# One expert weight's low halves made on GpSimd, and a logits addition made one head later

**Profiler page.** How to read it: one execution, slowest core, us unless ns; L and a number is a source line. 1 busy time by engine, 2 the same in 40 slices (tenths; PEclk the granted TensorE clock), 3 DMA queues, 4 the chain that set the end, 5 groups by cost and what they waited for, 6 DMA issues and landing times.

```text
span 1165.6 us, 22128 instructions
## 1 busy us (share of the span) xinstructions
PE 1112.2 (95%) x7821; PEld 931.7 (80%) x7821; DVE 757.0 (65%) x1710; ACT 537.6 (46%) x945; POOL 444.6 (38%) x335
## 2 busy tenths in 40 slices
PE   7999999999999999999968999999789999999996
PEld 6777677777777777777667999989679999999995
DVE  7667767876688767886236677767636556655541
ACT  3565555555555555555413444344234534444320
POOL 0666667678766786667710000000100000000100
PEclk9999999999999999999979999999989999999999
DMA  5262224233322332222267414184593463141100
GB/s 129 60 217 61 72 72 134 72 86 75 86 72 62 86 99 70 65 54 66 93 208 259 168 36 181 31 312 154 186 325 101 173 250 115 41 172 36 45 10 14
DMA packets 74398, 132.61 MB, mean 114 GB/s; under 512 B 11040, under 2 KB 29472, under 8 KB 74320
## 3 DMA queue, kind: packets, MB, share of 16 engines
q1 hardware_dynamic: 43424, 50.58, 16.5%
q10 hardware_dynamic: 26240, 69.22, 16.3%
q0 software_dynamic: 4656, 11.79, 2.9%
HBM read 106.12 MB, written 19.24 MB: 108 GB/s over the span
## 4 chain that ended last, share of the span: by engine, by line
PE 83%; DVE 9%; issue 2%; DMA 2%; ACT 1%; ACTq 1%; POOL 1%; DVEq 0%; SPq 0%; POOLq 0%
PE PS L723 20%; PE PS L574 11%; PE PS L491 8%; PE PS L557 8%; PE PS L544 8%; PE PS L558 6%; PE PS L740 6%; PE PS L736 6%; PE PS L737 6%; DVE W2L L1130 2%; DVE mx L1026 2%; PE PS L611 1%; PE PS L602 1%; PE PS L755 1%; PE PS L587 1%
## 5 line engine op out<-in xcount | busy, mean ns | idle before, releaser
L443 POOL TENSOR_TENSOR arena_a<-arena_a,arena_p 128x576 f32<-128x576 f32 x224 | 333.6, 1489 | 104.9 <-ACT arena_p L839 87.7
L1026 DVE TENSOR_REDUCE mx<-PS 128x1 f32<-128x384 f32 (+1 forms) x480 | 246.4, 550 | 110.4 <-PE PS L544 106.9
L723 PE MATMUL PS<-moe,W 128*128 128x128 f32 x2432 | 281.7, 277 | 1.7 <-ACT moe L925 1.7
L723 PEld LDWEIGHTS PS<-moe,W 128*128 128x128 f32 x2432 | 278.8, 193 | 4.1 <-ACT moe L925 2.4
L839 ACT ACTIVATE arena_p<-PS 128x576 f32<-128x576 f32 x288 | 187.4, 652 | 158.0 <-PE PS L558 152.5
L557 PE MATMUL PS<-QHT,KA 128*128 128x288 f32 x576 | 192.2, 337 | 0.5 <-ACT QLT L850 0.5
L544 PE MATMUL PS<-KA,QHT 128*128 128x384 f32 (+1 forms) x480 | 173.5, 363 | 10.5 <-DVE mx L1026 10.5
L1130 DVE TENSOR_TENSOR W2L<-W2R,W2H 128x1024 fp32r<-128x1024 f32 x148 | 175.7, 1247 | 4.3 <-ACT W2H L811 4.3
L558 PE MATMUL PS<-QLT,KB 65*128 65x288 f32 x576 | 169.3, 297 | 0.0
L811 ACT CAST W2H<-W2R 128x1024 fp32r<-128x1024 f32 x148 | 144.3, 1048 | 51.7 <-PE PS L740 40.7
L574 PE MATMUL PS<-arena_p,arena_a 128*64 128x288 f32 x1152 | 160.5, 414 | 0.0
(11 more groups left out here) (173 smaller groups left out, 1168.0 us busy)
## 6 DMA issues: line engine op xcount, KB each, us to landing
W<-in_moe_w ACTq DMA_DIRECT2D x16, 2048.0 KB, 14.3
W2R<-in_moe_w ACTq DMA_DIRECT2D x16, 2048.0 KB
moe<-xs SPq DMA_DIRECT2D x40, 258.0 KB, 2.7
arena_a<-in_k SPq DMA_DIRECT2D x32, 288.0 KB, 2.9
arena_a<-in_v SPq DMA_DIRECT2D x32, 288.0 KB, 2.8
KB<-KA SPq DMA_DIRECT2D x32, 288.0 KB
arena_a<-in_q SPq DMA_DIRECT2D x32, 256.0 KB, 3.2
xs<-padrow SPq DMA_DIRECT2D x8, 258.0 KB, 3.4
```

The lines of the kernel that those rows point to most:

```text
L443: nc.gpsimd.tensor_tensor(Acc[u], Acc[u], P[u][:, t, :], ALU.add).then_inc(acc_step, 1)
L723: last = nc.tensor.matmul(PS[:, HB + f // 4, (f % 4) * PN:(f % 4 + 1) * PN], W1[s][:, d, f * PN:(f + 1) * PN], xT[:, d, :], start=(d == 0) ...
L1026: vec.reduce_max(mx3[0:n, t, c:c + 1], PS[0:n, MXB + b % 2, 0:KB_], AX.X).then_inc(pr_max, 1)
```

**Timings so far.**

| | before |
|---|---|
| median of three runs | 1167.61 us (1166.71 to 1170.45) |
| the profiled execution | 1167.38 us, span 1165.6 us, mean granted clock 0.985 |
| TensorE matmul busy | 1112.2 us (95%) |
| VectorE busy | 757.0 us (65%) |
| ScalarE busy | 537.6 us (46%) |
| GpSimd busy | 444.6 us (38%) |
| W2 low halves on VectorE (line 1130) | 148 of them, 175.7 us, mean 1247 ns |
| W2 high halves on ScalarE (line 811) | 148 of them, 144.3 us, mean 1048 ns |
| GpSimd additions (line 443) | 224 of them, 333.6 us, mean 1489 ns |

**Computes.**

```python
def _attn_ref(q, k, v):                       # q, k, v: (4, 8, 1152, 64)
    q_pool = q.reshape(B, H, S // 2, 2, D).mean(axis=3)
    scores = scale * np.matmul(q_pool, k.transpose(0, 1, 3, 2))
    scores = scores - np.max(scores, axis=-1, keepdims=True)
    attn = np.exp(scores)
    attn = attn / (np.sum(attn, axis=-1, keepdims=True) + 1e-09)
    return np.matmul(attn, v)
...
def _moe_ref(x, w_skip, w_gate, w1, w2):      # x: (2304, 512), F = 1024
    do_compute = x @ w_skip > 0
    ...
    logits = xc @ w_gate
    e_idx = np.argmax(logits, axis=1)         # gate_w: softmax value of the chosen expert
    for e in range(E):
        h = np.maximum(xc[mask] @ w1[e], 0.0)
        y[mask] = gate_w[mask, None] * (h @ w2[e])
    out[do_compute] = xc + y
```

**Change tried.** GpSimd gets a function `first_w2_low`, called behind its additions of the heads 3 to 6, and subtracts one quarter of the first W2 in each. VectorE's call of `w2_low` in the head's body is gone. The last two statements of VectorE's `divide`, which add a head's logits to those of its batch, become a function `add_logits`, called two bodies later for the same head (behind block 5's maximum and the low half of K, where `divide` stood at the end of the body before); for the last head it is called behind the loop.

```diff
--- before.py
+++ after.py
@@ -442,6 +442,14 @@
                         pool.wait_ge(acc_step, ACCS * g + t - 1)
                         nc.gpsimd.tensor_tensor(Acc[u], Acc[u], P[u][:, t, :], ALU.add).then_inc(acc_step, 1)
 
+            def first_w2_low(c):
+
+                f = slice(c * WF, (c + 1) * WF)
+                pool.wait_ge(w_hi[0], c + 1)
+                ins = nc.gpsimd.tensor_tensor(W2L[0][:, f, :], W2R[0][:, f, :], W2H[0][:, f, :].bitcast(f32), ALU.subtract)
+                if c == WCH - 1:
+                    ins.then_inc(w_lo[0], 1)
+
             def scatter_rows(b, tiles=range(TB)):
 
                 pool.wait_ge(rt_rows, b + 1)
@@ -453,6 +461,8 @@
 
             for h in range(FIRST, LAST + 1):
                 accumulate(h)
+                if h in SPLIT_IN:
+                    first_w2_low(SPLIT_IN.index(h))
                 if h in SCATTER_IN:
                     scatter_rows(*SCATTER_IN[h])
             scatter_rows(B - 1)
@@ -1049,6 +1059,10 @@
                     dve.wait_ge(rt_scat[b % 2], 16 * TB * (b // 2))
                 vec.tensor_tensor(xrow[b % 2][:, :, c:c + D].rearrange("p (a j) d -> p j a d", a=2), T,
                                   by.broadcast_to([OP, OJ, 2, D]), ALU.mult).then_inc(norm, 1)
+
+            def add_logits(g):
+
+                b = g // H
                 dve.wait_ge(norm, HEAD_NORM * g + 3)
                 Lb = L[:, b * TB:(b + 1) * TB, :].rearrange("p (a j) n -> p j a n", a=2)
                 vec.tensor_tensor(Lb, Lb, tmpL[:, :, :, :], ALU.add).then_inc(norm, 1)
@@ -1121,10 +1135,10 @@
                 if ins is not None:
                     ins.then_inc(rt_chain, 1)
 
-            def w2_low(m, w, before, chunks=range(WCH)):
+            def w2_low(m, w, before):
 
                 s = w % W2S
-                for c in chunks:
+                for c in range(WCH):
                     f = slice(c * WF, (c + 1) * WF)
                     dve.wait_ge(w_hi[m], before + (c + 1))
                     ins = vec.tensor_tensor(W2L[s][:, f, :], W2R[s][:, f, :], W2H[s][:, f, :].bitcast(f32),
@@ -1152,8 +1166,8 @@
                             k_low(h + 2, 2)
                         if b == 7:
                             q_low(h + 2)
-                    if h in SPLIT_IN and b == 9:
-                        w2_low(0, 0, 0, [SPLIT_IN.index(h)])
+                    if b == 5 and has(h - 2):
+                        add_logits(h - 2)
                     route_in(b)
                 if has(h + 1):
                     negate_max(h + 1)
@@ -1167,6 +1181,7 @@
                 body(h)
 
 
+            add_logits(NH - 1)
             for done, n in enumerate([*range(8), *range(11, 17), 8, 9, 10, 17]):
                 route_step(B - 1, n, done)
```

**Estimate beforehand.** The prediction took TensorE to bound the attention stage in the bodies of heads 3 to 6, waiting there for VectorE's maxima. Its sum was 1167.6 - 4.8 + 0.2 = 1163.0 us, range 1161.0 to 1165.5.

**Outcome.** Change in run time: -0.39%.

The changed kernel took 1163.63 us (median of nine runs, 1162.36 to 1165.65) against 1167.63 us before (nine runs, 1166.01 to 1170.72): ratio 0.9961, 95% interval 0.9949 to 0.9974. That is 4.0 us less (the ratio of the two medians would be 0.9966, a little above the ratio formed over the runs).

What follows compares the result with a forecast made beforehand.

Steps and rivals of the forecast that it cites:

- The wait in the four bodies: Attention, heads 3 to 6: TensorE waits for maxima behind VectorE's W2 subtraction; moving it saves four times 1.19 us, 4.8 us.
- ScalarE's copy of the high half: Bodies of heads 3 to 6: the copy stays, but ScalarE's next work waits for TensorE, so it counts for little.
- 0.2 us on the slow side: An addition of 0.2 us in the forecast's sum, with no place in the kernel given for it.
- GpSimd takes an estimated 2.5 us: Heads 3 to 6: subtraction of 2.5 us in 2.11 us of idle; next additions some 0.5 us late, off the path.
- The logits addition counted for zero: VectorE's 0.30 us addition moves from a place with 0.82 us idle behind it to one with 1.66 us: zero.
- The way to slower: Heads 3 to 6: each GpSimd subtraction stops VectorE's maxima for 2.5 us, costing 10 us, about 1173 us; slower: chance 0.04.
- The sum: Whole kernel: 1167.6 - 4.8 + 0.2 = 1163.0 us, range 1161.0 to 1165.5.

Runs made afterwards that it cites:

- the two series: The changed kernel against the kernel before, measured twice: 1163.63 against 1167.63 us, then 1164.63 against 1167.28 us.
- the first series: The full change against the kernel before, first measurement, nine runs each: 1163.63 against 1167.63 us, ratio 0.9961.

**Why the prediction was right in its range and wrong in one term.**

The main cause of the measured outcome (1163.63 us against 1167.63, ratio 0.9961) is the subtraction of the first W2's low halves leaving VectorE. With this part alone the kernel took 1160.90 us against 1167.07 us, and each of the four bodies of heads 3 to 6 went from 18.33 to 17.13 us, 4.8 us together. There VectorE's subtraction took 2.34 us, of which some 1.1 us were a hold-up behind an addition of GpSimd (the same subtraction takes 1.22 us in the expert stage), and TensorE stood still for 1.16 us. The moved logits addition works against it: alone it took the kernel to 1169.22 us, and its bodies from the first to the last division were 2.0 us longer.

- *The wait in the four bodies, 4.8 us.* The prediction said that TensorE waits there for VectorE, and took the size from the lengths of bodies with and without the subtraction. Right to 0.1 us: the sum over the attention stage's bodies fell from 526.93 to 522.15 us with this part alone.
- *ScalarE's copy of the high half, which stays, counted for little.* Right: with the copy in place a body of heads 3 to 6 is as long as an ordinary one, 17.13 against 17.12 us. The sum also held 0.2 us on the slow side that it tied to no row; the four bodies show no such term.
- *GpSimd takes an estimated 2.5 us, and the next head's additions start 0.5 us late without harm.* The subtraction took 2.38 us, and the next addition started no later than before (6.35 us behind the product in the division's step, in both), so nothing had to be caught up.
- *The logits addition counted for zero.* This step failed. The prediction looked at an ordinary body, where 1.66 us of idle time stands behind the new place, and there it costs nothing indeed. But in four bodies of each of three batches VectorE fills that idle time with routing steps, and the first three of the four grew. In the second the 0.31 us push the low half of Q from 0.06 us ahead of GpSimd's next addition to 0.22 us behind it, and it takes 1.55 us in place of 0.48 us. TensorE waits for the maxima behind it; this makes 1.4 us in three bodies. In the first and the third a routing step starts behind GpSimd's addition (1.27 us in place of 0.17 us in the first) and delays the maxima by 0.14 and 0.08 us. The nine bodies are 2.0 us longer. With the addition kept out of the routing bodies alone, the bodies' sum was 522.10 us against 524.22 us.
- *The way to slower: the two engines hold each other up, at 10 us.* The mechanism named was real, but it struck elsewhere. The bodies with GpSimd's subtraction were as long as ordinary ones, and the maxima, which read PSUM, kept 0.55 us (the prediction had read 0.53); the block hit VectorE's other SBUF operations in the routing bodies, against GpSimd's ordinary additions. It cost 2.0 us, not 10. And in the kernel before it was a part of what the change removed: the subtraction on VectorE stood behind such an addition.
- *The sum.* It forecast 4.6 us less and 1163.0 us. By the bodies 2.7 us less are explained (524.22 and 524.09 against 526.9 us), and the two series measured 4.0 and 2.65 us less. So that the first series came so close to the forecast was in part luck, by the scatter of the runs. One place where executions differ is the start: three traces of the unchanged kernel had their first division at 56.73, 57.24 and 54.29 us, with a granted clock of 0.83 between 30 and 40 us in the late two and 1.00 in the early one.

What stays open: why the first series came out at 4.0 us, where 2.7 lies just outside its interval (3.0 to 6.0 us), and the W2 part alone at 6.2 us. Single runs differ at the start; that this explains a difference of medians was not shown. The stretch behind the last division, 581.3 to 581.9 us in three traces of the kernel before and 583.0 and 583.5 us in two of the changed one, pulls the other way, and its cause was not traced.

**What to carry to other kernels.**

An operation that is small against the idle time behind it can still cost, if that idle time is filled in some turns of the loop: look at the fullest turn, not at the usual one. Moving work between two engines that block each other is judged by the starts of their operations: 0.3 us can turn a start just ahead of the other engine into one just behind it. To judge a change of a few microseconds, sum the lengths of the pipeline's bodies between two fixed instructions: they repeated to 0.13 us here, where runs of one kernel spread over 2 to 7 us. Such a sum tells nothing of the stages outside it, so look at these as well.

**What the runs showed of the hardware that was not expected.**

- A short VectorE operation that started behind a GpSimd addition ended only after that addition: 0.25 us became 1.47 us beside an addition of 1.50 us, 0.48 us became 1.55 us, and the subtraction of 1.22 us became 2.34 us. The operation that started 0.06 us ahead was not held up, and GpSimd's two additions took 3.25 us in place of 3.03 us.
- The clock of TensorE in the first 40 us differs from one execution to the next of the same program: granted 0.83 or 1.00 in the same 10 us stretch, with TensorE busy for 79 to 89% of it. The first divisions of these executions lay up to 2.95 us apart; that the clock is the cause was not shown.
